# Eight buffers for q, k and values, merged small loads, and a new order of tables and mixes in a windowed attention with a two-stage MLP

## The diff under test

Both rings grow from four to eight buffers. In the SyncE queue the value load of a cell now follows the q and k load two cells further on, and starts behind GpSimd's first memset. The two counts come in one load on ScalarE's queue, the three vectors in one load of 48 bytes per partition. ScalarE makes three of the first tables ("odd" of pair 0, and one head each of "first" and "odd"), VectorE one head of "first" and all later ones; waits on them are by head. The tables are spread over other steps (TABLE_AT), and the mixes of the token shift move by a step (MIX_AT, LOW_OF), so that they alternate. The first weight unit is loaded one cell earlier. ScalarE's copy of cell 0's transposed probabilities goes between the exponentials of cell 1.

```diff
+    RING = 8
-        muk, mur, omk, omr, gln = (sb(n, [P, C]) for n in ("muk", "mur", "omk", "omr", "gln"))
+        vecs = sb("vecs", [P, 3, C])
+        muk, mur, gln = (vecs[:, n, :] for n in range(3))
+        omk, omr = (sb(n, [P, C]) for n in ("omk", "omr"))
-        qk_cell = [ab(f"qk_cell{i}", [P, HB + KW]) for i in range(4)]
-        v_cell = [ab(f"v_cell{i}", [P, 3, 2, D]) for i in range(4)]
+        qk_cell = [ab(f"qk_cell{i}", [P, HB + KW]) for i in range(RING)]
+        v_cell = [ab(f"v_cell{i}", [P, 3, 2, D]) for i in range(RING)]
-        MIX_AT, LOW_OF = (5, 6, 10, 11, 15, 16, 20, 21), {8: 0, 9: 1, 13: 2, 14: 3, 18: 4, 19: 5}
-        WEIGHTS_AFTER, WEIGHTS_AT, LOW_AT = (6, 14, 18), (7, 17, 22), (12, 23)
+        MIX_AT, LOW_OF = (5, 7, 9, 11, 15, 16, 20, 21), {8: 0, 10: 1, 12: 2, 14: 3, 18: 4, 19: 5}
+        WEIGHTS_AFTER, WEIGHTS_AT, LOW_AT = (5, 14, 18), (6, 17, 22), (13, 23)
+        TABLE_AT = (0, 1, 2, 3, 4, 5, 7, 9, 11, 13)
-        TABLES = [("first", 0), ("first", 1), ("odd", 1), ("first", 2), ("odd", 2), ("first", 3), ("odd", 3),
+        TABLES = [("first", 1), ("odd", 1), ("first", 2), ("odd", 2), ("first", 3), ("odd", 3),
-        def load_cell(sp, c):
-            if c >= 4:
+        def load_qk(sp, c):
+            if c >= RING:
                 for u in range(2):
-                    sp.wait_ge(s_full[u], 2 * (c - 3))
-            sp.dma_start(qk_cell[c % 4][:, :], qk_cells[c]).then_inc(d_qk[c % 4], 16)
-            if c >= 4:
+                    sp.wait_ge(s_full[u], 2 * (c - RING + 1))
+            sp.dma_start(qk_cell[c % RING][:, :], qk_cells[c]).then_inc(d_qk[c % RING], 16)
+
+        def load_v(sp, c):
+            if c >= RING:
                 for u in range(2):
-                    sp.wait_ge(pv_done[u], c - 3)
-            sp.dma_start(v_cell[c % 4][:, :, :, :], v_cells[c]).then_inc(d_v[c % 4], 16)
+                    sp.wait_ge(pv_done[u], c - RING + 1)
+            sp.dma_start(v_cell[c % RING][:, :, :, :], v_cells[c]).then_inc(d_v[c % RING], 16)
...
         def sync(sp):
-            sp.dma_start(counts_i[:, 0:2], n_global.bitcast(I32).partition_broadcast(P)).then_inc(d_counts, 16)
-            for c in range(CELLS):
-                load_cell(sp, c)
-                if c == 4:
-                    for dst, src in ((muk, mu_k), (mur, mu_r), (gln, g_ln)):
-                        sp.dma_start(dst[:, :], src.rearrange("(c p) -> p c", p=P), allow_slow_non_contiguous=True).then_inc(d_const, 16)
+            sp.wait_ge(pool_const, 1)
+            for c in range(CELLS + 2):
+                if c < CELLS:
+                    load_qk(sp, c)
+                if c >= 2:
+                    load_v(sp, c - 2)
+                if c == 6:
+                    sp.dma_start(vecs[:, :, :], vectors).then_inc(d_const, 16)
                 if c in WEIGHTS_AFTER:
                     load_unit(sp, WEIGHTS_AFTER.index(c))
...
         def act_table(ac):
-            ac.wait_ge(const, C_DIST)
-            for h in range(2):
-                ac.activation(table["odd"][:, h, :], dist[:, :], ACT.Copy, scale=table_scale(h)).then_inc(tab_act, 1)
+            ac.wait_ge(const, C_NEAR)
+            for kind, h, d in (("odd", 0, dist), ("first", 1, dist_first), ("odd", 1, dist)):
+                if kind == "first":
+                    ac.wait_ge(const, C_DIST)
+                ac.activation(table[kind][:, h, :], d[:, :], ACT.Copy, scale=table_scale(h)).then_inc(tab_act, 1)
 
         def scalar(ac):
-            ac.dma_start(counts_i[:, 2:4], n_local.bitcast(I32).partition_broadcast(P)).then_inc(d_counts, 16)
+            ac.dma_start(counts_i[:, :], counts.bitcast(I32).partition_broadcast(P)).then_inc(d_counts, 16)
...
                     act_exp(ac, i, 0)
+                    if i == 1:
+                        act_pT(ac, 0)
                     act_exp(ac, i, 1)
-                if 0 <= i - 1 < CELLS:
+                if 1 <= i - 1 < CELLS:
                     act_pT(ac, i - 1)
...
-            ve.wait_ge(d_counts, 32)
+            ve.wait_ge(d_counts, 16)
...
-            dve_table(ve, 0)
+            ve.wait_ge(const, C_DIST)
+            ve.tensor_scalar(table["first"][:, 0, :], dist_first[:, :], table_scale(0), None, ALU.mult).then_inc(tab_own, 1)
...
-                if i + 1 < len(TABLES):
-                    dve_table(ve, i + 1)
+                if i in TABLE_AT:
+                    dve_table(ve, TABLE_AT.index(i))
```

More of the change, by code:

```diff
@@ L16, with windowed_attention_mlp @@
 NEG_DIST = 2.0 ** 60
-def windowed_attention_mlp(nc, q, k, v, qk_cells, v_cells, n_global, n_local, mu_k, mu_r, w_k, w_v, w_r, g_ln, w_ch1, w_ch2, out):
+def windowed_attention_mlp(nc, q, k, v, qk_cells, v_cells, counts, vectors, w_k, w_v, w_r, w_ch1, w_ch2, out):
     B, H, S, D = q.shape
@@ L114, in flat @@
             return a.rearrange("p b n -> p (b n)")
-        pool_const, const, tab, tab_act, even, exact, om_done = (sem(n) for n in ("pool_const", "const", "tab", "tab_act", "even", "exact", "om_done"))
+        pool_const, const, tab, tab_own, tab_act, even, exact, om_done = (sem(n) for n in ("pool_const", "const", "tab", "tab_own", "tab_act", "even", "exact", "om_done"))
         d_const, d_counts = sem("d_const"), sem("d_counts")
-        d_qk, d_v = ([sem(f"{n}{slot}") for slot in range(4)] for n in ("d_qk", "d_v"))
+        d_qk, d_v = ([sem(f"{n}{slot}") for slot in range(RING)] for n in ("d_qk", "d_v"))
         s_full, pv_done, pT_full = ([sem(f"{n}{u}") for u in range(2)] for n in ("s_full", "pv_done", "pT_full"))
@@ L138, in windowed_attention_mlp @@
         POOL_IDENT, POOL_REL, POOL_COL, POOL_ALL = 2, 3, 4, 8
-        C_DIST, C_ALL = 14, 15
+        C_NEAR, C_DIST, C_ALL = 13, 14, 15
         S_BANK, P_BANK, O_BANK = (0, 1, 2, 3), (4, 5), (6, 7)
@@ L444, in pool_one_less @@
         def pool_one_less(po):
-            po.wait_ge(d_const, 48)
+            po.wait_ge(d_const, 16)
             for one, mu in ((omk, muk), (omr, mur)):
@@ L516, in pe_scores @@
         def pe_scores(pe, c):
-            pe.wait_ge(d_qk[c % 4], 16 * (c // 4 + 1))
+            pe.wait_ge(d_qk[c % RING], 16 * (c // RING + 1))
             if c:
@@ L522, in pe_scores @@
                     head = slice(u * D, (u + 1) * D)
-                    pe.matmul(score_view(c, j, u), qk_cell[c % 4][head, j * P:(j + 1) * P], qk_cell[c % 4][head, HB + j * P:HB + j * P + window(c, j)], start=True, stop=True
+                    pe.matmul(score_view(c, j, u), qk_cell[c % RING][head, j * P:(j + 1) * P], qk_cell[c % RING][head, HB + j * P:HB + j * P + window(c, j)], start=True, stop=True
                               ).then_inc(s_full[u], 1)
@@ L554, in pe_weighted @@
         def pe_weighted(pe, c):
-            pe.wait_ge(d_v[c % 4], 16 * (c // 4 + 1))
+            pe.wait_ge(d_v[c % RING], 16 * (c // RING + 1))
             if c >= 2:
@@ L564, in pe_weighted @@
                     for u in range(2):
-                        ins = pe.matmul(x_view(c)[u * D:(u + 1) * D, j * P:(j + 1) * P], v_cell[c % 4][0:rows, chunk, u, :],
+                        ins = pe.matmul(x_view(c)[u * D:(u + 1) * D, j * P:(j + 1) * P], v_cell[c % RING][0:rows, chunk, u, :],
                                         pT[c % 2][0:rows, pT_slot(j, u, s), :], start=s == len(used) - 1, stop=s == 0, skip_group_check=True)
@@ L864, in dve_maximum @@
                 kind, hp = table_of(c, j)
-                if (kind, hp) == ("odd", 0):
-                    ve.wait_ge(tab_act, 2)
-                else:
+                if (kind, hp) in TABLES:
                     ve.wait_ge(tab, 2 * TABLES.index((kind, hp)) + 2)
@@ L870, in dve_maximum @@
                     n = 2 * j + u
+                    if (kind, hp, u) == ("first", 0, 0):
+                        ve.wait_ge(tab_own, 1)
+                    elif (kind, hp) in (("first", 0), ("odd", 0)):
+                        ve.wait_ge(tab_act, {1: 2, 2: 1, 3: 3}[n])
                     ve.wait_ge(s_full[u], 2 * c + j + 1)
@@ L1060, in attention_cells @@
     return np.ascontiguousarray(np.concatenate([q_c, k_c], axis=2)), np.ascontiguousarray(v_c.reshape(NB * B * NP, P, 3, 2, D))
-_IN = ["q", "k", "v", "n_global", "n_local", "moe_mu_k", "moe_mu_r", "moe_w_k", "moe_w_v", "moe_w_r", "moe2_g_ln", "moe2_w_ch1", "moe2_w_ch2"]
+_IN = ["q", "k", "v", "counts", "vectors", "moe_w_k", "moe_w_v", "moe_w_r", "moe2_w_ch1", "moe2_w_ch2"]
 def kernel(**inputs):
@@ L1073 @@
     qk_cells, v_cells = attention_cells(*(_np.asarray(inputs[name]) for name in "qkv"))
-    laid_out = dict(inputs, qk_cells=qk_cells, v_cells=v_cells)
+    counts = _np.concatenate([_np.atleast_1d(_np.asarray(inputs[name])) for name in ("n_global", "n_local")])
+    vectors = _np.stack([_np.asarray(inputs[name]).reshape(-1, 128) for name in ("moe_mu_k", "moe_mu_r", "moe2_g_ln")]).transpose(2, 0, 1)
+    laid_out = dict(inputs, qk_cells=qk_cells, v_cells=v_cells, counts=counts, vectors=vectors)
     for name in _IN[0:3] + ["qk_cells", "v_cells"] + _IN[3:]:
```

## The computation

```python
def attention(q, k, v, n_global=8, n_local=96):
    scores = q @ k^T / sqrt(64)
    rel = pos_q - pos_k
    is_global, is_local = pos_k < n_global, (rel >= 0) & (rel < n_local)
    dist = where(is_global & ~is_local, n_local, abs(rel))
    scores = where(is_global | is_local, scores - slope[head] * dist, -1e9)
    return softmax(scores) @ v
def moe(x):                       # x: 2 x 768 x 512, x_prev: shifted by one token
    xk = mu_k * x + (1 - mu_k) * x_prev
    xr = mu_r * x + (1 - mu_r) * x_prev
    return sigmoid(xr @ w_r) * (relu(xk @ w_k) ** 2 @ w_v)    # w_k: 512 x 1024
def moe2(x):
    xn = (x - mean) / sqrt(var + 1e-6) * g_ln
    return x + relu(xn @ w_ch1) @ w_ch2                       # w_ch1: 512 x 2048
```

## Where the time went without the edit

| | us |
|---|---|
| median of 3 runs | 527.42 (524.73 to 528.57) |
| the profiled execution's own time | 527.91 |
| its span | 526.0 |
| PE busy | 515.0 (98%) |
| DVE busy | 279.5 (53%) |
| ACT busy | 246.4 (47%) |
| POOL busy | 50.4 (10%) |

### Profiler output for the unedited kernel

The page is one execution under the profiler, slowest core; times in us unless marked ns, Lnnn a source line. Parts: engine busy times, 40 slices in busy tenths (PEclk is TensorE's granted clock), DMA queues, the critical chain, the costliest instruction groups (busy, mean ns, idle before and its releaser), DMA issues.

```text
span 526.0 us, 7912 instructions
## 1 busy us (share of the span) xinstructions
PE 515.0 (98%) x2880; PEld 415.9 (79%) x2880; DVE 279.5 (53%) x590; ACT 246.4 (47%) x497; POOL 50.4 (10%) x93
## 2 busy tenths in 40 slices
PE   7799999999999999999999999999999999999997
PEld 6577777788888888888888888888888888888885
DVE  6788892848876344321389753444173134444122
ACT  6789993667565444321175645353143113342110
POOL 3547762000000000000000000000000000000000
PEclk8979999999999999999999999999999999999999
DMA  5746651332232332423242232323422324233302
GB/s 180 225 133 198 211 160 44 101 100 80 83 117 84 97 102 80 108 93 100 100 160 81 82 119 80 103 76 104 120 75 86 112 89 161 89 111 82 119 1 80
DMA packets 40984, 56.87 MB, mean 108 GB/s; under 512 B 4080, under 2 KB 25584, under 8 KB 40944
## 3 DMA queue, kind: packets, MB, share of 16 engines
q1 hardware_dynamic: 39072, 53.20, 32.3%
q10 hardware_dynamic: 1872, 3.15, 1.7%
HBM read 53.19 MB, written 3.15 MB: 107 GB/s over the span
## 4 chain that ended last, share of the span: by engine, by line
PE 93%; DMA 4%; SPq 1%; DVE 1%; issue 0%; DVEq 0%
PE bank L648 15%; PE bank L651 15%; PE bank L647 15%; PE bank L607 13%; PE bank L594 8%; PE bank L596 8%; PE bank L599 4%; PE bank L601 4%; DMA qk_cell<-in_qk_cells 4%; PE bank L523 3%; PE bank L565 3%; PE bank L542 2%; PE bank L551 1%; PE bank L663 1%; DVE probs L872 0%
## 5 line engine op out<-in xcount | busy, mean ns | idle before, releaser
L951 DVE TENSOR_TENSOR wlo<-raw,whi 128x1024 fp32r<-128x1024 f32 x76 | 92.7, 1220 | 110.9 <-PE bank L651 110.9
L728 ACT ACTIVATE whi<-raw 128x1024 fp32r<-128x1024 f32 x75 | 79.4, 1059 | 126.7 <-PE bank L651 126.7
L648 PE MATMUL bank<-whi,up_lo 128*128 128x512 f32 x240 | 94.5, 394 | 0.0
L647 PE MATMUL bank<-whi,up_hi 128*128 128x512 f32 x192 | 75.8, 395 | 0.0
L651 PE MATMUL bank<-wlo,up_hi 128*128 128x512 f32 x192 | 75.6, 394 | 0.0
L594 PE MATMUL bank<-z_hi,whi 128*128 128x512 f32 x192 | 75.6, 394 | 0.0
L596 PE MATMUL bank<-z_lo,whi 128*128 128x512 f32 x192 | 75.5, 393 | 0.0
L922 DVE SCALAR_TENSOR_TENSOR up_lo<-bank,up_hi 128x512 fp32r<-128x512 f32 x48 | 33.2, 692 | 71.5 <-ACT up_hi L770 71.5
L770 ACT ACTIVATE up_hi<-bank 128x512 fp32r<-128x512 f32 x48 | 28.7, 598 | 79.3 <-PE bank L607 79.3
L648 PEld LDWEIGHTS bank<-whi,up_lo 128*128 128x128 f32 x240 | 45.1, 188 | 10.5
L607 PE MATMUL bank<-z_hi,wlo 128*128 128x512 f32 x192 | 52.4, 394 | 0.0
(11 more groups left out here) (99 smaller groups left out, 698.9 us busy)
## 6 DMA issues: line engine op xcount, KB each, us to landing
raw<-in_moe_w_ch SPq DMA_DIRECT2D x48, 512.0 KB, 3.6
qk_cell<-in_qk_cells SPq DMA_DIRECT2D x24, 308.0 KB, 3.6
raw<-in_moe_w_k SPq DMA_DIRECT2D x12, 512.0 KB, 3.4
raw<-in_moe_w_v SPq DMA_DIRECT2D x12, 512.0 KB, 3.5
v_cell<-in_v_cells SPq DMA_DIRECT2D x24, 192.0 KB, 2.4
raw<-in_moe_w_r SPq DMA_DIRECT2D x6, 512.0 KB, 3.4
out<-x_tok ACTq DMA_DIRECT2D x12, 256.0 KB, 2.2
counts_i<-in_n_local ACTq DMA_DIRECT2D x1, 1.0 KB, 2.3
```

The lines of the kernel that those rows point to most:

```text
L647: pe.matmul(o, x_hi_[:, f, ts], hi[:, w], start=f == 0, stop=False, skip_group_check=True)
L648: pe.matmul(o, x_lo_[:, f, ts], hi[:, w], start=False, stop=False, skip_group_check=True)
L728: ac.activation(whi[u % NW], raw[u % NW][:, :], ACT.Copy).then_inc(w_hi, 1)
L951: ve.tensor_tensor(wlo[u % 2][:, :], raw[u % NW][:, :], whi[u % NW].bitcast(F32), ALU.subtract).then_inc(w_lo, 1)
```

## On the chip

New time over old: 0.993, so faster.

| | before | after |
|---|---|---|
| median, us | 526.39 (524.73 to 528.84, 8 runs) | 522.45 (522.23 to 524.41, 8 runs) |
| ratio to before | 1 | 0.993, 95% interval 0.9908 to 0.9953 |
| the profiled execution's own time, us | 527.91 | 522.23 |
| its span, us | 526.0 | 520.4 |

The kernel is about 0.7% faster, some 3.9 us by the medians. The spans of the two profiled executions differ by more, 5.6 us: the profiled execution of before is a long one of its kernel, 1.5 us above the median, and that of after the shortest of eight.

What follows compares the result with a forecast made beforehand. TensorE was taken to bound the kernel, the SyncE queue the attention's first third. Loads 5.9, cells 9 to 23 0.5 and start 0.7, less 0.8, sum to 6.3 us saved: 521.1 us, range 518.8 to 524.0.

Steps and rivals of the forecast that it cites:

- likeliest case: Whole kernel: faster by over 1%, chance 0.63, against 0.35 within 1% and 0.02 slower by over 1%.
- The main cause: SyncE queue, attention's first third: value loads waiting for weighted values four cells back hold up q and k loads.
- What it credited to eight buffers: Block 0: eight buffers let the transfers be issued many steps ahead, so 5.9 us go.
- the 5.9 us: Block 0: 1.0 us over in cells 3 to 5, 2.4 at cell 7, 2.5 in cells 7 to 9.
- the 2.5 us of the prediction: Cells 7 to 9: 7.8 us where some 5.3 would do at full clock, granted clock 0.51 for 5 us.
- Start: Kernel start, VectorE waiting 0.96 us for counts: one load on the free queue and a shorter first table give perhaps 0.7.
- The early low clock: Early in the kernel: the lower clock stays; counted with denser steps in the 0.8 us back.
- Denser steps: Attention steps run into already full ScalarE and VectorE, with mixes of 0.6 to 0.75 us; with early low clock, 0.8 back.
- the prediction's clean step: Block 0: one step taken as the measure for late cells, 20.91 - 18.55 = 2.36 us.
- Cells 9 to 23: Steps of 3.04 us there: alternating mixes and tables and fewer late loads give perhaps 0.5 us.
- The way to end slower: First cells: load burst delays them, idle holds the clock low for some 15 us of work; about 529 us, slower chance 0.02.

## Looking back

### Why the prediction was right in its direction and too large

The prediction gave 521.1 us, 6.3 us under the 527.42 us of the three executions it had; measured were 522.45 us and, against 526.39 us for eight executions of before, 3.9 us. Its range (518.8 to 524.0) held the time; its likeliest case (faster by over 1%) did not come. A part of the nearness is luck: had it started from 526.39 us, the same sum would have given 520.1 us, and missed by 2.4 us instead of 1.4.

**The main cause was right.** The time came mostly from the order of the loads. In the kernel before, a value load waited in the SyncE queue for the weighted values four cells back and held up the q and k loads behind it, so that in the profiled execution TensorE waited 3.5 us for q and k. With nothing changed but the order of that queue, each value load behind the q and k of two cells further on, the kernel took 523.66 us against 526.36, ratio 0.9948 (0.9926 to 0.997): 2.7 us of the 3.9.

**What it credited to eight buffers is the order's as well.** The prediction said that "with eight buffers these transfers are issued many steps ahead". With the rings grown alone the kernel took 524.55 us against 526.44, and its cells 3 to 9 took the same 16.20 us as with the order alone; but the whole change with four buffers took 522.75 us, within the scatter of the 522.45 with eight. Either remedy takes TensorE's waits for q and k away, and the depth adds nothing measurable to the order.

**The step that was too large is the 5.9 us that the loads were to give back in the first block (3.4 us for late cells 5 and 7, 2.5 us for the lower clock behind cell 7): the medians show 2.7.** The prediction read them from one execution, 527.91 us long, and entered them as if every execution paid them. In that execution they were there: cells 3 to 9 took 20.60 us, and 15.63 after the change, 5.0 us less. The clock is a real part. Filling the idle of TensorE ahead of cells 1 and 7 with useless transposes, the loads issued as late as ever, kept the mean granted clock at 0.999 or more in twelve of twelve executions and took the kernel from 526.44 to 524.81 us; in its profiled execution cells 7 to 9 took 5.25 us instead of 7.72, the 2.5 us of the prediction. But only 15 of 52 executions of before had a mean granted clock of 0.994 or less, as the profiled one had (0.990); of one set of 29, ten were at 1.0, nine of them between 524.6 and 525.7 us. So the typical kernel before lost less than the one in the profile. By the medians: clock 526.4 to 524.8, 1.6 us; late transfers as such, 524.8 to 523.7, 1.1 us; the rest of the change, 523.7 to 522.5, 1.2 us; together 3.9. Each of these differences is uncertain by about 1 us.

The late transfer varies too. Cell 7's load stood directly behind a weight unit of 512 KB and took 6.6 us to land in the profiled execution of before, 5.5 in that of the filled kernel; this put cell 7 about 1 us later in the first. The prediction did not look at the weight unit. With the new order alone the same load took 6.8 us, and cost nothing, because it was issued 5.3 us earlier.

The Trainium skill, in "TensorE: Matmul & The Clock Gate", section "HAM oscillation — how this bites in real kernels", tells of a kernel in which waits for transfers between bursts of matmuls throw TensorE back to its lower clock. The trace of before shows the same in kind: 2.12 us idle ahead of cell 7, then a granted clock of 0.51 for 5 us.

**Start: 0.7 us predicted, about 0.2 found.** Cell 3's scores began at 12.42 us instead of 12.84, but the profiled execution of before had a low clock there (0.80 from 5 to 10 us, 0.85 from 10 to 15). With the order alone and with the filling, which keep the old start and had 1.00 there, cell 3 came at 12.67 and 12.63; set against these, 0.2 us are left. The counts were read at 3.93 us instead of 4.07; the kernels with the order or the rings alone, which keep the two loads, read them at 3.97 and 4.19, so one load in place of two shows no gain clear of scatter. The early low clock, which the prediction kept, was absent from the profiled execution of after.

**Denser steps: -0.8 us predicted (with the early low clock in it), -0.9 found.** Cells 3 to 8 started at 12.42 and 25.12 us in after, 2.54 us a step where the prediction's clean step, one without a wait, had been 2.36.

**Cells 9 to 23: 0.5 us predicted, 0.1 found** (42.51 against 42.38 us). But against the kernel with the new queue order alone, which took 42.63 us from 28.87 to 71.50, after is 0.2 us shorter here, 0.6 shorter from cell 3 to 9 (16.20 to 15.63) and 0.25 ahead at cell 3 (12.67 to 12.42): about 1.1 us that belong to tables, mixes and the merged small loads together, in line with the 1.2 by the medians. Which of them carries it was not separated.

**The way to end slower did not come about.** It was that the burst of loads delays the first cells and TensorE's clock stays at its lower level for some 15 us of work. The first scores came at 5.11 us instead of 4.95, but the kernel with the old load order and the rest of the change has them at 5.11 too, so the burst is not the cause, and the clock stayed up. The lower level did show with the rings grown alone: in the profiled execution the first three cells ran slowly, for some 8 us, and cell 3 came at 14.56 us; that execution took 525.48 us and was still faster than the median of before. No run shows the 15 us.

### What to carry to other kernels

In a queue that issues in program order, look for the load whose buffer is freed last and move it behind those whose buffers are free sooner; here this did all that doubling the buffers did, at no space. Look too at what is issued directly ahead of a load that comes late: the q and k behind a 512 KB weight unit took 5.4 to 6.8 us to land, where the median in the kernel before was 3.6. A profile is one execution: where its time stands well off the lowest, compare its mean granted clock with the other executions before a stretch at the lower clock is entered in a sum in full. An idle stretch of TensorE cost the wait here and, in some executions, slow matmuls behind it, so the worth of removing it is a distribution. Its spread shrinks with it: 524.4 to 530.3 us in 52 executions of before, 523.1 to 525.5 in twelve with the new order alone.

### What the runs showed of the hardware

The record of the granted clock did not show every slow stretch. With the rings grown alone the windows view from 5 to 10 us reads 1.00:

```profile
5.00:10.00 5.00, 3.78 (x29) 2.82 (x28) 3.49 (x21) 3.30 (x14) 0.98 (x5) 1.00 1.04 398
```

and yet the scores of three cells in and behind it (at 5.41, 8.00 and 10.56 us) took 1.57 us each instead of 0.89. Durations of one known shape tell the level where the record is silent. Nor is the mean granted clock a full measure of an execution: of the kernel before, one at 1.000 took 527.80 us and two at 0.996 took 528.95 and 529.23, as long as those at 0.990 to 0.994. What made these long, an unrecorded low clock or slower transfers, is not known, so the share of 15 in 52 counts the recorded cases only. Why the opening is slow in some executions and not in others stays open. Five of the twelve executions of that kernel took 525.3 to 525.7 us at a mean granted clock of 0.999, five took 523.3 to 523.9 at 0.997 to 1.0; that this is the slow opening is argued from the one profiled, not shown. Two of the twelve with the new order alone were as long, 525.25 and 525.49 us at 1.000 and 0.999.
